# Start of an attention and two-layer MoE kernel: padded first loads, other TensorE dummies, a moved product, and two output terms moved ahead

## The chip, the cores and the metric

The kernel runs on one core of a Trainium2 chip. A core has five engines that run side by side: TensorE (PE; PEld is its weight load), VectorE (DVE), ScalarE (ACT), GpSimd (POOL) and SyncE (SP, which here only issues DMAs); 16 DMA engines move data between HBM and the core's SBUF. The metric is the device time of one execution in microseconds (us), lower is better; for one core it is the span from the first to the last instruction plus a little around it. Three timed runs of the kernel before gave 934.98, 935.38 and 937.36 us.

## The reference

Three stages, all in float32. `r`, `k`, `v`, `w` are (4, 8, 768, 48): batch, heads, sequence, head size.

```python
for t in range(S):                       # linear attention with a decaying state
    cur = einsum('bhd,bhe->bhde', u[None] * kt, vt)
    y[:, :, t] = einsum('bhd,bhde->bhe', rt, state + cur)
    state = wt[:, :, :, None] * state + einsum('bhd,bhe->bhde', kt, vt)
x = y, as (3072, 384)
h = x @ w_in                             # 384 -> 2048
x = (h * clip(h + 3, 0, 6) / 6) @ w_out  # 2048 -> 384
xn = x / sqrt(mean(x * x) + 1e-6) * rms_g
out = (silu(xn @ w_gate) * (xn @ w_val)) @ w_out2   # 384 -> 1536 -> 384
```

## The kernel before, in words

Attention is done in chunks of 64 steps. A group `g` is a chunk of 64 steps of two of the four batches: 24 groups. For each, DVE makes the running product of the decays (`prep_scan`, a scan over `dec` into `cum`), its reciprocals (`prep_inv`, four of them) and `ki` = k times reciprocal (`prep_k`); POOL makes `rd` = r times `cum` (`prep_r`). PE then makes the scores (`scores`), ACT fills the diagonal with the bonus term (`fill_bonus`), DVE masks (`mask_scores`), and PE makes `outputs`, the chunk's state sums (`sums`, from the transposed keys of `keys`) and the part that comes from the old state (`across`). The result, transposed, is the input of the first MoE layer: ACT and DVE split it into a high and a low part (`x1_hi`, `x1_lo`), since the MoE products are made of three products of rounded parts (hi x hi, hi x lo, lo x hi).

The first two groups are special. Their bonus comes from `rk_mul` on POOL (r times k, tile `xo`), PE's `bonuses` (with `u_h`, the bonus vector) and `copy_bonus` on ACT. Their loads of `rkt` are issued by ACT, all other loads of `dec` and `rkt` by SP. `dec` and `rkt` hold one head of a pair in partitions 0 to 47 and the other in partitions 64 to 111. Partitions 48 to 63 are never loaded, but the instructions run over partitions 0 to 111, so in the kernel before they are filled once: with 1.0 in `dec` (DVE, L869, semaphores `oned`), with 0.0 in `rkt` (POOL, L992, semaphores `zeroed`). The load of a slot's lower half (`j == 0`) waits for that.

The first MoE layer runs in passes `e` = 0 to 6 over 16 steps `f`. In a step PE makes `up(e, f)` (three weight slices times three terms, into `bank0` or `bank1`) and then `down(e, f - 2)` (into `acc`), two steps behind, while ACT and DVE make the activation (`up_gate`, `hidden`), ACT and POOL its two parts (`g_hi`, `g_lo`). Passes 0 and 1 have half the tokens (256 columns), the others 512. At `f` = 0 and 1 the term of `down` is that of the pass before: `down(e - 1, 14)` and `down(e - 1, 15)`. Attention of later groups is interleaved, four steps a group. `up(e, 0)` needs the last groups' rows, which partly reach `xs` by six small DMAs of SP (`move_y3`, semaphore `s_x1mv`). The second layer (`tile2`) follows.

At the very start, PE has nothing to do until the first loads are in. It runs dummies there: `busy(n)` issues n float32 products of `ones` with `ones` into `acc`, which nobody reads. A float32 product stands in the trace as two weight loads and two matmuls. All instructions of PE are written out one after the other, without loops. Each engine takes its own in the written order; a semaphore wait holds up what is behind it. DMA queues q1 (issued by SP) and q10 (by ACT) carry data, q8 carries blocks of instructions.

The change touches `load_dec`, `load_rk`, ACT's first loads, DVE's and POOL's first fills, POOL's order of `rk_mul` and `prep_r`, PE's dummies, and `down` in `run1` of PE. In the kernel before, the start of PE reads (L1254 on): dummies, `bonuses(0)`, `scores(0)`, `keys(0)`, `bonuses(1)`, `sums(0)`, dummies, `scores(1)`, `outputs(0)`, `outputs(1)`, `keys(1)`, then pass 0.

Of the kernel before, what the change touches and what calls it, by code (L numbers as in the profile page):

```python
# [34 lines left out]
P = 128  # L35
# [32 lines left out]
def build(nc, decT, rkT, valN, rkN, u, u_heads, w_in, w_out, w_gate, w_val, w_out2, rms_g, out, x2_dram):  # L68
    with ExitStack() as ctx:
# [3 lines left out]
        def sem(name):  # L73
            return ctx.enter_context(nc.semaphore(name))
# [94 lines left out]

        zeroed = [sem(f"zeroed{i}") for i in range(2)]  # L170
        oned = [sem(f"oned{i}") for i in range(2)]
        s_val0, s_val3, s_rkt, p_bn, s_half, s_last = (sem(n) for n in ("s_val0", "s_val3", "s_rkt", "p_bn", "s_half", "s_last"))
# [35 lines left out]
        def slot(g):  # L208

            return g % 2  # L210
# [9 lines left out]
        def has_state(g):  # L220

            return g < GROUPS - SETS

        STATE_INCS = 3
# [115 lines left out]
        def _(sp):  # L340
            def load_dec(g):

                need(sp, s_cum, g - 1)
                for j in (1, 0):
                    if g < 2 and j == 0:
                        sp.wait_ge(oned[g], 1)
                    sp.dma_start(dec[HI2 * j:HI2 * j + D, slot(g), :, :, :], decT[g // SETS, g % SETS, j]).then_inc(ldD[slot(g)], 16)

            def load_rk(g):

                need(sp, s_ki, g - 1)
                need(sp, s_rd, g - 1)
                if PLACED <= g < 2 * PLACED:
                    sp.wait_ge(s_rkt, g - 1)
                for j in (1, 0):
                    sp.dma_start(rkt[HI2 * j:HI2 * j + D, slot(g), :, :, :, :], rkT[g // SETS, g % SETS, j]).then_inc(ldR[slot(g)], 16)

# [114 lines left out]
        def _(act):  # L472
# [159 lines left out]
            for g in range(2):  # L632
                for j in (1, 0):
                    if j == 0:
                        act.wait_ge(zeroed[g], 1)
                    act.dma_start(rkt[HI2 * j:HI2 * j + D, g, :, :, :, :], rkT[0, g, j]).then_inc(ldR[g], 16)
            act.dma_start(u_h[0:DP, :, :, :], u_heads).then_inc(ldH, 16)
# [58 lines left out]
        def _(dve):  # L696
# [170 lines left out]
            dve.memset(half[:, :], 0.5).then_inc(s_half, 1)  # L867
            for q in range(2):
                dve.memset(dec[32:HI2, q, :, :, :], 1.0).then_inc(oned[q], 1)  # L869
            dve.memset(first1[:, :, :, 1:T1], 0.0).then_inc(s_first1, 1)  # L870
# [44 lines left out]
        def _(pool):  # L915
# [27 lines left out]
            def rk_mul(g):  # L943

                landed(pool, ldR, g, 2)
                r_in, k_in = (rkt[0:DP, g, i, :, :, :].rearrange("p a b t -> p a (b t)") for i in range(2))
                pool.tensor_tensor(rk_t[g][0:DP, :, :], r_in, k_in, ALU.mult).then_inc(s_rkt, 1)

            def prep_r(g):

                q = slot(g)
                landed(pool, ldR, g, 2)
                pool.wait_ge(s_cum, g + 1)
                need(pool, p_y, g - 1)
                pool.tensor_tensor(*(t.rearrange("p a b t -> p (a b) t") for t in (
                    rd[0:DP, q, :, :, :], rkt[0:DP, q, 0, :, :, :], cum[0:DP, q, :, :, 0:T])), ALU.mult).then_inc(s_rd, 1)
# [33 lines left out]

            for q in range(2):
                pool.memset(rkt[32:HI2, q, :, :, :, :], 0.0).then_inc(zeroed[q], 1)  # L992
                pool.wait_ge(zeroed[q], 1)
            pool.memset(ident[:, :], 0.0).then_inc(s_id, 1)
# [9 lines left out]
            rk_mul(0)  # L1004
            prep_r(0)
            rk_mul(1)
            prep_r(1)
            for f in range(2):
# [24 lines left out]
        def _(pe):  # L1033
# [165 lines left out]
            def run1(e, par, steps, norm=None):  # L1199

                for f in range(NF1):
                    for phase, g in steps.get(f - 1, ()):
                        if phase == MEET and has_state(g):
                            sums_read(pe, g)
                    up(e, f, par)
                    for phase, g in steps.get(f, ()):
                        if phase == MEET:
                            meet(e, f, g)
                        if phase == INV1 and has_state(g + 1):
                            keys(g + 1)  # L1210
                    if (e, f) == (0, 2):
                        sums_read(pe, 0)
                    if f >= 2:
                        down(e, f - 2)
                    elif e:
                        down(e - 1, NF1 - 2 + f)
                    if norm:
                        norm(f)
# [30 lines left out]

            def busy(n):  # L1250

                for _ in range(n):
                    pe.matmul(ps_o[0][:, 0:P], ones[:, :].bitcast(F32), ones[:, :].bitcast(F32), start=True, stop=True)

            pe.wait_ge(s_ones, 1)
            busy(18)
            bonuses(0)
            pe.wait_ge(const, NCONST)
            scores(0)
            keys(0)  # L1260
            bonuses(1)
            pe.wait_ge(s_bonus, PLACED)
            sums(0)
            busy(3)
            scores(1)
# [85 lines left out]
```

## Time and profile before

| | |
|---|---|
| median of 3 timed runs | 935.38 us (934.98 to 937.36) |
| profiled execution, its own time | 937.9 us |
| its span | 936.2 us |
| PE, PEld busy | 98%, 82% of the span |
| DVE, ACT, POOL busy | 57%, 38%, 31% |
| mean granted PE clock | 0.993 of full |
| chain that ended last | PE 90%, DVE 4%, ACT 2%, issue 1%, DMA 1% |

A page of the profile gives busy time by engine, the span in 40 slices, DMA queues, the chain of work that ended last, and groups of instructions by line. Busy time of PE is not the whole story: matmuls overlap, so a wait shows only as a gap. The window view gives, for each engine, busy us and in brackets the number of instruction records that began or ran there. "issue" is time in which an engine waited for nothing that the profile shows.

### The profile page before, as it was taken

Reading aid. Unit: us, or ns where it says so; the run is one execution under the profiler, and the core shown is the slowest. Engines: PE = TensorE matmul, PEld = TensorE weight load, DVE = VectorE, ACT = ScalarE, POOL = GpSimd, SP = SyncE. Lnnn points to the kernel's source line nnn. Section 1 sums busy time; section 2 is a strip of 40 time slices with the busy share of each in tenths; the row PEclk is TensorE's granted clock in tenths of the full one; section 3 lists DMA queues with packets and bytes.
Section 4 is the critical chain, followed back from the end, with each engine's and each line's share of the span. In section 5 each row is a group of like instructions: output and inputs, shape, how many; then the busy total and the mean of one; then the engine's idle time right before and its main releaser. Section 6 shows DMA issues by size and latency. Waiting matters only on the chain.

```text
span 936.2 us, 17543 instructions
## 1 busy us (share of the span) xinstructions
PE 920.8 (98%) x7062; PEld 772.3 (82%) x7062; DVE 530.8 (57%) x754; ACT 359.8 (38%) x784; POOL 293.7 (31%) x246
## 2 busy tenths in 40 slices
PE   6999999999999999999999999999999999999998
PEld 6889878888888888888888888888888888888887
DVE  6898876667666766314774553463463373363332
ACT  3556554344444355336463223223223223223212
POOL 4789644544444444334351011011011001101000
PEclk8999999999999999999999999999999999999999
DMA  9775442233323231014221010010000001000000
GB/s 245 237 198 130 117 118 72 61 92 86 89 59 101 67 92 51 21 39 132 82 71 63 1 35 34 1 34 34 0 34 34 1 14 55 0 1 34 1 1 34
DMA packets 32944, 60.20 MB, mean 64 GB/s; under 512 B 6112, under 2 KB 19936, under 8 KB 32864
## 3 DMA queue, kind: packets, MB, share of 16 engines
q1 hardware_dynamic: 27152, 50.89, 19.0%
q10 hardware_dynamic: 5712, 8.20, 3.0%
q8 instruction: 56, 0.92, 0.4%
q14 instruction: 24, 0.20, 0.1%
HBM read 47.46 MB, written 9.44 MB: 61 GB/s over the span
## 4 chain that ended last, share of the span: by engine, by line
PE 90%; DVE 4%; ACT 2%; issue 1%; DMA 1%; POOL 0%; SPq 0%; DVEq 0%; ACTq 0%; POOLq 0%
PE acc L1055 34%; PE bank L1039 12%; PE bank L1041 11%; PE bank L1040 11%; PE pair L1041 5%; PE pair L1039 5%; PE pair L1040 5%; PE pair L1108 1%; DVE cum L704 1%; DVE ki L716 1%; PE pair L1137 1%; PE pair L1166 1%; PE acc L1089 1%; ACT att L501 1%; PE bank L1129 1%
## 5 line engine op out<-in xcount | busy, mean ns | idle before, releaser
L1055 PE MATMUL acc<-gs,w_dn 128*128 128x512 f32 (+1 forms) x1512 | 357.0, 382 | 0.0
L1055 PEld LDWEIGHTS acc<-gs,w_dn 128*128 128x128 f32 x1512 | 273.1, 188 | 53.8
L932 POOL TENSOR_TENSOR gs<-act_g,gs 128x512 fp32r<-128x512 f32 (+1 forms) x96 | 119.4, 1243 | 210.1 <-ACT gs L541 209.8
L1039 PE MATMUL bank<-xs,w_up 128*128 128x512 f32 (+1 forms) x480 | 180.8, 377 | 3.0 <-DMA xs<-y 1.4
L1040 PE MATMUL bank<-xs,w_up 128*128 128x512 f32 (+1 forms) x480 | 177.2, 369 | 0.0
L1041 PE MATMUL bank<-xs,w_up 128*128 128x512 f32 (+1 forms) x480 | 177.1, 369 | 0.0
L786 DVE SCALAR_TENSOR_TENSOR act_g<-act_u,bank 128x512 f32<-128x512 f32 (+1 forms) x112 | 67.5, 602 | 132.3 <-ACT act_u L533 131.6
L854 DVE TENSOR_TENSOR act_u<-act_u,bank 128x512 f32<-128x512 f32 x72 | 49.5, 687 | 146.9 <-ACT act_u L603 146.9
L533 ACT ACTIVATE act_u<-bank,half 128x512 f32<-128x512 f32 (+1 forms) x112 | 69.8, 623 | 134.1 <-PE bank L1041 133.9
L1039 PEld LDWEIGHTS bank<-xs,w_up 128*128 128x128 f32 x480 | 91.0, 190 | 20.4 <-DVE state L747 2.4
L607 ACT ACTIVATE gs<-act_g 128x512 fp32r<-128x512 f32 x72 | 45.5, 632 | 155.9 <-DVE act_g L860 155.9
L1040 PEld LDWEIGHTS bank<-xs,w_up 128*128 128x128 f32 x480 | 91.1, 190 | 15.4
L1041 PEld LDWEIGHTS bank<-xs,w_up 128*128 128x128 f32 x480 | 91.1, 190 | 15.2
L603 ACT ACTIVATE act_u<-bank 128x512 f32<-128x512 f32 x72 | 43.1, 598 | 149.0 <-PE bank L1041 149.0
L978 POOL TENSOR_TENSOR xs<-ntmp,xs 128x512 fp32r<-128x512 f32 x18 | 26.1, 1449 | 225.8 <-ACT xs L566 225.8
L541 ACT ACTIVATE gs<-act_g 128x512 fp32r<-128x512 f32 (+1 forms) x96 | 57.2, 596 | 87.6 <-DVE act_g L786 87.0
L716 DVE RECIPROCAL ki<-cum 112x128 f32<-112x128 f32 x96 | 83.8, 916 | 0.1
L860 DVE TENSOR_TENSOR act_g<-act_u,pair 128x512 f32<-128x512 f32 x72 | 49.5, 688 | 52.0 <-PE pair L1041 51.3
L864 DVE TENSOR_TENSOR gs<-act_g,gs 128x512 fp32r<-128x512 f32 x72 | 55.3, 768 | 36.8 <-ACT gs L607 36.3
L1039 PE MATMUL pair<-xs,w_up 128*128 128x512 f32 x144 | 56.0, 389 | 0.0
L1040 PE MATMUL pair<-xs,w_up 128*128 128x512 f32 x144 | 56.0, 389 | 0.0
L1041 PE MATMUL pair<-xs,w_up 128*128 128x512 f32 x144 | 56.0, 389 | 0.0
(119 smaller groups left out, 1107.7 us busy)
## 6 DMA issues: line engine op xcount, KB each, us to landing
rkn<-in_rkN SPq DMA_DIRECT2D x22, 384.0 KB, 4.0
rkt<-in_rkT SPq DMA_DIRECT2D x44, 192.0 KB, 3.6
val<-in_valN SPq DMA_DIRECT2D x22, 256.0 KB, 3.0
dec<-in_decT SPq DMA_DIRECT2D x48, 97.5 KB, 2.3
x<-x_dram SPq DMA_DIRECT2D x6, 768.0 KB, 4.2
x_dram<-xo SPq DMA_DIRECT2D x5, 768.0 KB, 4.2
out<-xo SPq DMA_DIRECT2D x5, 768.0 KB, 3.3
raw_dn<-in_w_out SPq DMA_DIRECT2D x14, 192.0 KB, 5.0
```

Source lines behind the costliest of these rows:

```text
L533: act.activation(act_u[:, f % 2, tok], ps_h[f % 2][:, tok], ACT.Relu, scale=1.0 / 6.0, bias=half[:, 0:1]).then_inc(s_u, 1)
L541: act.activation(gs[:, f % GRING, 0, tok], act_g[:, f % 2, tok], ACT.Copy).then_inc(s_ghi, 1)
L716: dve.reciprocal(ki[0:DP, q, p, :, :], cum[0:DP, q, p, :, 1:T1]).then_inc(s_inv, 1)
L786: dve.scalar_tensor_tensor(out=g_of(e, f), in0=act_u[:, f % 2, tok], scalar=1.0, in1=ps_h[f % 2][:, tok], op0=ALU.min, op1=ALU.mult).then_ ...
L854: dve.tensor_tensor(act_u[:, f % 2, :], act_u[:, f % 2, :], ps_h[f % 2][:, :], ALU.mult).then_inc(s_silu, 1)
L860: dve.tensor_tensor(act_g[:, f % 2, :], act_u[:, f % 2, :], ps_v[f % 2][:, :], ALU.mult).then_inc(s_h, 1)
L864: dve.tensor_tensor(gs[:, f % GRING, 1, :], act_g[:, f % 2, :], gs[:, f % GRING, 0, :].bitcast(F32), ALU.subtract).then_inc(s_hlo, 1)
L932: pool.tensor_tensor(gs[:, f % GRING, 1, tok], act_g[:, f % 2, tok], gs[:, f % GRING, 0, tok].bitcast(F32), ALU.subtract).then_inc(s_glo, 1)
L1039: pe.matmul(dst, w_hi, x_hi, start=first, stop=False)
L1040: pe.matmul(dst, w_hi, x_lo, start=False, stop=False)
L1041: last = pe.matmul(dst, w_lo, x_hi, start=False, stop=end)
L1055: last = pe.matmul(ps_o[m][:, tok], w[:, wp, m * P:(m + 1) * P], gs[:, f % GRING, xp, tok], start=f == 0 and a == 0, stop=f == nf - 1 and ...
```

## The change

It has four parts.

1. The host pads the arrays `decT` and `rkT` from 48 to 64 rows, with 1.0 and 0.0. For groups 0 and 1, the load of the lower half brings 64 rows in place of 48, so that the fills on DVE (two) and POOL (two), and the waits of SP and ACT for them, go. Later loads take 48 rows of the padded array.
2. POOL runs `prep_r(1)` ahead of `rk_mul(1)`.
3. PE's dummies: in place of 18 large ones at the start, 12 times one large (128x128) and three small (32x32); two more large ones behind `bonuses(0)`, one behind `bonuses(1)`, and six in place of three behind `sums(0)`.
4. In passes 1 and 2, `down(e - 1, 14)` stands ahead of `up(e, 0)` and not behind it.

```diff
-                    if g < 2 and j == 0:
-                        sp.wait_ge(oned[g], 1)
-                    sp.dma_start(dec[HI2 * j:HI2 * j + D, slot(g), :, :, :], decT[g // SETS, g % SETS, j]).then_inc(ldD[slot(g)], 16)
+                    n = rows_of(g, j)
+                    sp.dma_start(dec[HI2 * j:HI2 * j + n, slot(g), :, :, :], decT[g // SETS, g % SETS, j, 0:n]).then_inc(ldD[slot(g)], 16)
...
-                    if j == 0:
-                        act.wait_ge(zeroed[g], 1)
-                    act.dma_start(rkt[HI2 * j:HI2 * j + D, g, :, :, :, :], rkT[0, g, j]).then_inc(ldR[g], 16)
+                    n = rows_of(g, j)
+                    act.dma_start(rkt[HI2 * j:HI2 * j + n, g, :, :, :, :], rkT[0, g, j, 0:n]).then_inc(ldR[g], 16)
...
-            for q in range(2):
-                dve.memset(dec[32:HI2, q, :, :, :], 1.0).then_inc(oned[q], 1)
...
-            for q in range(2):
-                pool.memset(rkt[32:HI2, q, :, :, :, :], 0.0).then_inc(zeroed[q], 1)
-                pool.wait_ge(zeroed[q], 1)
...
             rk_mul(0)
             prep_r(0)
+            prep_r(1)
             rk_mul(1)
-            prep_r(1)
...
+                    if e and f == 0 and e < 3:
+                        down(e - 1, NF1 - 2)
                     up(e, f, par)
...
-                    elif e:
+                    elif e and (f == 1 or e >= 3):
                         down(e - 1, NF1 - 2 + f)
...
-            busy(18)
+            for _ in range(12):
+                busy(1)
+                busy(3, 32, 32)
             bonuses(0)
+            busy(2)
             pe.wait_ge(const, NCONST)
             scores(0)
             keys(0)
             bonuses(1)
+            busy(1)
             pe.wait_ge(s_bonus, PLACED)
             sums(0)
-            busy(3)
+            busy(6)
             scores(1)
```

The small form of `busy(n, rows, cols)` multiplies the first 32 columns of `ones` with the first 32; `rows_of(g, j)` is 64 for `g < 2 and j == 0`, else 48.

PE at the start, before (`ones`: dummies; `u_h,xo`: `bonuses`; `rd,ki`: `scores`; `ident,ki`: `keys`):

```order
L1253 MATMUL acc<-ones 128x128 x18
L1154 MATMUL acc<-u_h,xo 64x2 x8
L1108 MATMUL pair<-rd,ki 64x64 x16
L1118 MATMUL bank<-ident,ki 128x112 x4
L1154 MATMUL bank<-u_h,xo 64x2 x8
L1129 MATMUL bank<-val,kiT 64x48
```

and of the change (the first two rows stand 12 times in turn, here twice and the last time):

```order
L1251 MATMUL acc<-ones 128x128
L1251 MATMUL acc<-ones 32x32 x3
L1251 MATMUL acc<-ones 128x128
L1251 MATMUL acc<-ones 32x32 x3
...
L1251 MATMUL acc<-ones 32x32 x3
L1150 MATMUL acc<-u_h,xo 64x2 x8
L1251 MATMUL acc<-ones 128x128 x2
L1104 MATMUL pair<-rd,ki 64x64 x16
L1114 MATMUL bank<-ident,ki 128x112 x4
L1150 MATMUL bank<-u_h,xo 64x2 x8
L1251 MATMUL acc<-ones 128x128
L1125 MATMUL bank<-val,kiT 64x48
```

Ahead of `scores(1)` PE now has 18 less and 48 more products at the start, and 2, 1 and 3 more behind: 36 more.

POOL at the start, before (`xo`: `rk_mul`; `rd`: `prep_r`):

```order
L992 MEMSET rkt 32x1024 x2
L994 MEMSET ident 128x128
L995 MEMSET att 128x128
L998 ISA
L998 AFFINE_SELECT ident<-ident 128x128
L1000 AFFINE_SELECT att<-att 128x128
L1002 MEMSET state 128x768
L1003 MEMSET val 128x768
L947 TENSOR_TENSOR xo<-rkt 112x512
L955 TENSOR_TENSOR rd<-rkt,cum 112x512
L947 TENSOR_TENSOR xo<-rkt 112x512
L955 TENSOR_TENSOR rd<-rkt,cum 112x512
```

and of the change:

```order
L990 MEMSET ident 128x128
L991 MEMSET att 128x128
L994 ISA
L994 AFFINE_SELECT ident<-ident 128x128
L996 AFFINE_SELECT att<-att 128x128
L998 MEMSET state 128x768
L999 MEMSET val 128x768
L946 TENSOR_TENSOR xo<-rkt 112x512
L954 TENSOR_TENSOR rd<-rkt,cum 112x512 x2
L946 TENSOR_TENSOR xo<-rkt 112x512
```

The two fills are gone, and the second `xo` stands behind both `rd`.

PE where pass 1 gives way to pass 2, before (`gs,w_dn`: `down`; `xs,w_up` with 128x512: `up(2, 0)` and on):

```order
L1118 MATMUL bank<-ident,ki 128x112 x4
L1055 MATMUL acc<-gs,w_dn 128x256 x9
L1039 MATMUL bank<-xs,w_up 128x512
L1040 MATMUL bank<-xs,w_up 128x512
L1041 MATMUL bank<-xs,w_up 128x512
L1039 MATMUL bank<-xs,w_up 128x512
L1040 MATMUL bank<-xs,w_up 128x512
L1041 MATMUL bank<-xs,w_up 128x512
L1039 MATMUL bank<-xs,w_up 128x512
L1040 MATMUL bank<-xs,w_up 128x512
L1041 MATMUL bank<-xs,w_up 128x512
L1055 MATMUL acc<-gs,w_dn 128x256 x9
```

and of the change:

```order
L1114 MATMUL bank<-ident,ki 128x112 x4
L1051 MATMUL acc<-gs,w_dn 128x256 x18
L1035 MATMUL bank<-xs,w_up 128x512
L1036 MATMUL bank<-xs,w_up 128x512
L1037 MATMUL bank<-xs,w_up 128x512
```

Nine products of `down(1, 14)` moved from behind `up(2, 0)` to ahead of it; `down(0, 14)` moved in the same way at pass 1.

## Rows read from the trace of the kernel before

**Rows 1.** The page: busy time, and the queue of instruction blocks (packets, MB).
```profile
PE 920.8 (98%) x7062; PEld 772.3 (82%) x7062; DVE 530.8 (57%) x754; ACT 359.8 (38%) x784; POOL 293.7 (31%) x246
...
q8 instruction: 56, 0.92, 0.4%
```
**Rows 2.** Windows: length; busy us (records) by engine; granted PE clock; DMA share; GB/s.
```profile
0.00:19.57 19.57, 13.53 (x220) 12.47 (x221) 14.59 (x20) 8.18 (x30) 10.47 (x17) 0.86 0.96 233
19.57:21.55 1.98, 0.01 (x2) 0.00 (x1) 0.00 (x0) 0.00 (x0) 0.00 (x0) 0.50 1.08 317
24.62:45.42 20.80, 20.77 (x185) 19.45 (x185) 18.84 (x29) 10.44 (x31) 16.50 (x15) 0.92 0.76 231
119.48:936.20 816.72, 813.33 (x5418) 672.37 (x5418) 431.26 (x604) 295.60 (x588) 206.54 (x159) 1.00 0.16 47
```
**Rows 3.** Timeline of PE: start us, length, line, count, idle time before and its releaser.
```profile
3.30 6.23 PE L1253 MATMUL acc<-ones 128*128 128x128 f32 x36 [3.30 <-DVE ones L873]
...
14.76 1.65 PE L1253 MATMUL acc<-ones 128*128 128x128 f32 x6
17.17 1.13 PE L1108 MATMUL acc<-rd,ki 48*64 48x64 f32 x32 [0.76 <-DVE ki L723]
...
21.55 0.37 PE L1144 MATMUL pair<-att,val 64*64 64x64 f32 x2 [1.98 <-issue]
...
24.65 0.55 PE L1039 MATMUL bank<-xs,w_up 128*128 128x256 f32 x1 [0.48 <-DVE xs L770]
...
45.74 0.69 PE L1108 MATMUL pair<-rd,ki 48*64 48x64 f32 x32 [0.32 <-POOL rd L955]
...
116.75 1.32 PE L1055 MATMUL acc<-gs,w_dn 128*128 128x256 f32 x9
119.48 0.47 PE L1039 MATMUL bank<-xs,w_up 128*128 128x512 f32 x1 [1.42 <-DMA xs<-y]
```
**Rows 4.** Timeline of DVE at the start.
```profile
5.47 1.24 DVE L704 TENSOR_TENSOR_SCAN cum<-dec,first 112x520 f32<-112x520 f32 x1 [2.23 <-DMA dec<-in_decT]
...
10.24 1.41 DVE L723 TENSOR_TENSOR ki<-rkt,ki 112x512 f32<-112x512 f32 x1
11.57 1.23 DVE L704 TENSOR_TENSOR_SCAN cum<-dec,first 112x520 f32<-112x520 f32 x1
...
16.33 0.69 DVE L723 TENSOR_TENSOR ki<-rkt,ki 112x512 f32<-112x512 f32 x1
```
**Rows 5.** Timeline of POOL: the products of groups 0 and 1, and `g_lo(1, 14)`.
```profile
9.84 1.26 POOL L947 TENSOR_TENSOR xo<-rkt 112x512 f32<-112x512 f32 x1 [0.93 <-DMA rkt<-in_rkT]
12.95 1.18 POOL L955 TENSOR_TENSOR rd<-rkt,cum 112x512 f32<-112x512 f32 x1 [1.84 <-DVE cum L704]
...
115.92 0.93 POOL L932 TENSOR_TENSOR gs<-act_g,gs 128x256 fp32r<-128x256 f32 x1
```
**Rows 6.** DMA queues between 18.9 and 20.2 us.
```profile
q8 instruction: 1, 0.02, 5.2%
```
**Rows 7.** DMA queues between 25.7 and 25.9 us.
```profile
q8 instruction: 1, 0.02, 35.8%
```
**Rows 8.** DMAs issued between 16.2 and 18.8 us: engine, count, size, median us to landing.
```profile
rkt<-in_rkT SPq DMA_DIRECT2D x2, 192.0 KB, 8.7
raw_up<-in_w_in SPq DMA_DIRECT2D x1, 192.0 KB, 9.7
dec<-in_decT SPq DMA_DIRECT2D x1, 97.5 KB, 8.4
```
**Rows 9.** Windows again: records until PE came near two places.
```profile
0.00:12.05 12.05, 7.11 (x69) 6.87 (x72) 8.38 (x13) 3.56 (x11) 8.17 (x15) 1.00 0.89 204
0.00:18.50 18.50, 12.46 (x191) 11.59 (x195) 14.01 (x20) 8.18 (x30) 10.47 (x17) 0.88 0.95 229
```
**Rows 10.** Windows of the clock: the fall, and the half-clock stretch of pass 0.
```profile
14.00:15.00 1.00, 1.00 (x33) 0.91 (x34) 1.00 (x2) 1.00 (x5) 0.13 (x1) 0.62 1.06 302
24.62:28.01 3.39, 3.36 (x16) 3.39 (x17) 2.11 (x5) 1.84 (x5) 3.31 (x4) 0.52 1.00 303
```

More of the change, by code:

```diff
@@ L168, in sum_bank @@
             return ps_o[2] if g == 0 else ps_h[g < B]
-        zeroed = [sem(f"zeroed{i}") for i in range(2)]
-        oned = [sem(f"oned{i}") for i in range(2)]
         s_val0, s_val3, s_rkt, p_bn, s_half, s_last = (sem(n) for n in ("s_val0", "s_val3", "s_rkt", "p_bn", "s_half", "s_last"))
@@ L222, in has_state, with rows_of @@
             return g < GROUPS - SETS
+        def rows_of(g, j):
+            return HI2 if g < 2 and j == 0 else D
         STATE_INCS = 3
@@ L355, in load_rk @@
                 for j in (1, 0):
-                    sp.dma_start(rkt[HI2 * j:HI2 * j + D, slot(g), :, :, :, :], rkT[g // SETS, g % SETS, j]).then_inc(ldR[slot(g)], 16)
+                    sp.dma_start(rkt[HI2 * j:HI2 * j + D, slot(g), :, :, :, :], rkT[g // SETS, g % SETS, j, 0:D]).then_inc(ldR[slot(g)], 16)
             def load_val(g):
@@ L1248, in down2, with busy @@
                 out_of_hidden(f, NF2, w_dn[:, f]).then_inc(p_dn2, 1)
-            def busy(n):
+            def busy(n, rows=P, cols=P):
                 for _ in range(n):
-                    pe.matmul(ps_o[0][:, 0:P], ones[:, :].bitcast(F32), ones[:, :].bitcast(F32), start=True, stop=True)
+                    pe.matmul(ps_o[0][0:rows, 0:cols], ones[:, 0:rows].bitcast(F32), ones[:, 0:cols].bitcast(F32), start=True, stop=True)
             pe.wait_ge(s_ones, 1)
-            busy(18)
+            for _ in range(12):
+                busy(1)
+                busy(3, 32, 32)
             bonuses(0)
+            busy(2)
             pe.wait_ge(const, NCONST)
@@ L1290, in chunks_transposed, with rows_padded @@
         return np.ascontiguousarray(x)
+    def rows_padded(x, value):
+        return np.pad(x, ((0, 0),) * 3 + ((0, HI2 - D),) + ((0, 0),) * (x.ndim - 4), constant_values=value)
     def swapped(heads):
@@ L1329 @@
     arrays = {
-        "decT": np.pad(chunks_transposed(inputs["w"]), ((0, 0),) * 6 + ((1, 0),)).reshape(NT, SETS, 2, D, PAIRS * PB * T1),
-        "rkT": np.stack([chunks_transposed(inputs[n]) for n in "rk"], axis=4).reshape(NT, SETS, 2, D, 2 * PAIRS * PB * T),
+        "decT": np.pad(rows_padded(chunks_transposed(inputs["w"]), 1.0), ((0, 0),) * 6 + ((1, 0),)).reshape(NT, SETS, 2, HI2, PAIRS * PB * T1),
+        "rkT": rows_padded(np.stack([chunks_transposed(inputs[n]) for n in "rk"], axis=4), 0.0).reshape(NT, SETS, 2, HI2, 2 * PAIRS * PB * T),
         "valN": np.pad(chunks_natural(inputs["v"]), ((0, 0),) * 5 + ((0, HI2 - D),)).reshape(NT, SETS, C, H * HI2),
```

## The prediction, as put on record before the change was run

> **What bounds the kernel now.** Read the page's busy times first: PE has a matmul in flight for 98% of the span [rows 1], so nothing that another engine saves counts unless PE stood still for it. Then the window view: from 119.48 us to the end PE is idle for 3.4 of 816.7 us [rows 2], and the change does not touch that stretch. All that can be won lies ahead of it. The PE timeline shows where PE stands before it: 3.3 us before the first dummy, 0.76 us for `ki`, a gap of 1.98 us marked "issue" inside `outputs(0)` (L1144), 0.48 us before pass 0 starts at 24.65, 0.32 us at 45.42, and 1.42 us at 118.06 for `move_y3`'s DMAs before pass 2 [rows 3]. Beside gaps there is the clock: it is granted fully until inside 14 to 15 us, then at the lower of its two levels (1.2 of 2.4 GHz), and it comes back at 28.0, where the stretch 24.62 to 28.01 ends with a mean of 0.52 [rows 10]. Before it fell PE had run only `scores`, `keys`, `bonuses` and `sums` for some 4 us; before it rose, 3.4 us of dense 256-column products.
>
> From 24.65 to 45.42 PE has no gap at all [rows 2, 3]. So the early part of the change is worth what it moves in the start of `up(0, 0)`, plus what it changes of the clock.
>
> The 1.98 us "issue" gap is the key reading. No engine works in it, PE sits in the middle of a row of equal products with no semaphore to wait for, and the DMAs run at full share [rows 2]. In just this time one packet of queue q8 is moved [rows 6]. q8 brings 56 packets of 0.92 MB in all, 16.4 KB each, for 7062 + 7062 records and some 390 waits of PE [rows 1], thus one packet per 256 or so. PE stops when it has done 220 matmuls and 221 weight loads [rows 2]; with the nine waits and the start's instructions that is the 450th. So I read: PE ran out of instructions, and a block for it was late. The next block would be needed 256 instructions on, and its packet runs near 25.8 [rows 7], long before PE gets there.
>
> When is a block asked for? If one is asked for when PE's queue comes within reach of the last one, that is at 450 - 256 = 194 for the first, and at 450 for the second. PE came within some 50 or 60 instructions of these at 12.05 us (69 + 72 records) and at 18.5 (191 + 195) [rows 9]; the packets came 7.0 us later (the first) and 7.3 later (the second, at 25.8). That is as slow as the data DMAs of that time, 8.4 to 9.7 us from issue to landing [rows 8]. From the first packet's start at 19.0, PE ran again at 21.55, 2.5 us on.
>
> **The change part by part.**
>
> Fills and waits (part 1). DVE's two fills go, so `ones` and the dummies come about 1 us earlier; nothing waits for them. The second `dec` load is freed of its wait for the first fill, at most 0.4 us. Against that, 16 more rows for each of four loads are about 0.2 MB; at the 233 GB/s of the start [rows 2] that is 0.8 us for all, of which a part lies ahead of the scan's data. The scan starts when `dec` lands, at 5.47 [rows 4]. Bounds -0.4 and +0.8; I take 0. From there DVE has no gap until `prep_k(1)` ends at 17.0.
>
> POOL's order (part 2). `prep_k(0)` takes 1.41 us while POOL runs `rk_mul(1)` at 9.84 to 11.10, `prep_k(1)` takes 0.69 with POOL idle [rows 4, 5]. With `rk_mul(1)` behind `prep_r(1)`, which waits for the second scan, POOL is idle there: -0.72 us, and `ki` of group 1 is ready at 16.3 in place of 17.0. The price: `rk_mul(1)` runs from about 13.3 to 14.6 in place of 9.84 to 11.10, so `bonuses(1)` moves from 12.95 to 14.6. Behind it on PE are `sums(0)` and the dummies; behind `copy_bonus(1)` on ACT the bonus fills of group 1 (2 us), done near 17.5. `outputs(1)` needs them only after 18.5, so this is hidden; were PE not held elsewhere, it would cost up to 0.5 us.
>
> Dummies (part 3). Six dummy matmuls took 1.65 us at the low clock, some 0.2 each in a row; 36 took 6.22 us, so 0.17 each [rows 2, 3]. `busy(6)` is 12 records: 1.3 us at the full clock, 2.8 at the low one, ahead of `scores(1)`. With `sums(0)` from 15.5 to 16.2, `scores(1)` starts at 17.5 (full clock) or 18.9 (low), against 17.17. Without the gap, what follows takes from 17.17 to 24.65 less 1.98, 5.5 us at the low clock, and about 3.5 at the full one. So by data alone `up(0, 0)` could start at 21.0 to 24.4.
>
> But the 36 added products are 144 more instructions. The first stop moves forward into `scores(1)`, the second block's to the second product of `up(0, 0)`. The first block is now asked for while the dummies run, near 8: with 7.0 + 2.5 us it is there at 17.5. No stall to speak of (bounds 0 and 1.5 us). The second is asked for when PE gets within reach of `scores(1)`, near 16.2: the packet at 23.4, PE goes on at 25.9. The same from the landing of that packet alone (1.1 us) would be 24.5. I take 25.4. So `up(0, 0)` proper starts at 25.4 and not 24.65: +0.75 us, in spite of data that is there at 21 to 24.4. The bounds: as if the block were never late, 21.0 (-3.65); with the 9.7 us of a data load plus the 1.4 from landing to going on, 27.3 (+2.65).
>
> The Trainium skill ("Runtime: NRT & Kernel Launch", section on instruction fetch mechanics) says that instructions come in blocks of 16 KiB, 256 instructions, that the next is fetched while the current one runs, and that crossing to it is mostly hidden. The block size agrees with the 16.4 KB per packet here. The 1.98 us gap says that crossing is not hidden in this stretch. By the page's "mostly hidden" the second block would cost nothing, which is the first rival below.
>
> Clock. At `up(0, 0)` PE is again after several us of small products and standing. I take the same 3.4 us at the low level, at no change. Bounds: never low, -1.7 us (half of 3.39 [rows 10]) and as much again on top, +1.7.
>
> The 0.32 us at 45.42 is a wait for POOL's `rd`; DVE, ACT and POOL get their data earlier than PE can use it, so it goes: -0.32 (bounds -0.32 and 0).
>
> Moved `down` (part 4). At pass 2 PE waits 1.42 us for `move_y3` [rows 3]. `down(1, 14)` has its last input from `g_lo(1, 14)` at 116.85 [rows 5], before PE is free at 118.06. Its 9 products take 1.07 us (1.32 with the drain) [rows 3], all inside the gap: -1.07. What is late next: ACT and DVE get `up(2, 0)` no earlier, and `up(2, 2)` comes 1 us sooner to the state update of group 8; bounds -1.07 and 0, I take -1.0. At pass 1 there is no gap to fill: 0; were `up(1, 2)` to wait for `hidden(1, 0)`, which is now one `down` (1.07) nearer, up to +0.6.
>
> Sum for the profiled execution: 0.75 - 0.32 - 1.0 = -0.6 us on its 937.9 us (span 936.2). The median of the timed runs is 2.5 us below that execution; I put the same difference on it: 935.38 - 0.6 = 934.8 us.
>
> **The rivals.**
>
> A, the blocks come in time. The only evidence of slow blocks is two packets; if the second is fetched in 4 us, as the packets of quieter stretches seem to be, data bounds `up(0, 0)`. It then starts at 21.0 to 24.4, say 22 with the clock up (-2.6), and the low stretch of 3.39 us is spared in half or whole (-1.3). With -0.32 and -1.0: -5.2, 930.2 us. For it: removing the gap of 1.98 alone is worth that much. Against: nothing in the change makes the DMA queues less full, they carry a bit more.
>
> B, slower: the second block comes as late as the slowest data load, and the clock stays low longer. PE stands still from about 21 to 27.3 (+2.65), and after so long a stand the low level lasts 1.7 us' worth more. With -1.0: +3.3, 938.7 us. It decides from the point where `up(0, 0)` goes on after 27 us. For it: loads issued at that time took up to 9.7 us [rows 8]. Against: both packets seen took 7.0 to 7.3.
>
> C, the early part does nothing and only the moved `down` counts, 934.3: that falls into the forecast's own range.
>
> **How the numbers follow.** The forecast (with C) gets 0.50, with its own range 932.6 to 937.0; A gets 0.36, B 0.14. Three tenths of a per cent is 2.8 us, about what a measurement of this kernel can tell from no change. Of A nearly all lies below 932.6 (0.33), of the forecast a tenth (0.05); of B 0.10 lies above 938.2, of the forecast 0.02. So faster 0.38, same 0.50, slower 0.12. The range: down to A's middle less a little, 929.8, up to B's, 938.2.
>
> **What would show it.** In the new profile: `prep_k(0)` at 0.7 us; no gap in `outputs(0)`; a gap marked "issue" behind the first product of `up(0, 0)`, ending near 25.4, with a q8 packet running about 1 to 2 us before its end; no gap or under 0.4 us before pass 2. Wrong, if the first 256-column product row runs through from before 24 us (then A), or if the clock's low stretch is not there.

## The result, and the profile after

| | before | after |
|---|---|---|
| median of timed runs | 935.22 us (934.98 to 937.36, 4 runs) | 942.62 us (941.9 to 943.21, 4 runs) |
| profiled execution, its span | 937.9, 936.2 us | 941.9, 940.2 us |

The ratio is 1.0074, 95% interval 1.0056 to 1.0091: slower by about 7 us. Forecast were 934.8 us and a range of 929.8 to 938.2. The two profiled executions differ by only 4.0 us, since that of the kernel before took 2.7 us more than its median and that of the change 0.7 less than its own.

The page of the profile after answers to [rows 1]:

```profile
PE 929.9 (99%) x7134; PEld 777.7 (83%) x7134; DVE 530.7 (56%) x752; ACT 359.7 (38%) x784; POOL 292.0 (31%) x244
```

PE is "busy" 9.1 us longer, with 72 records more (36 float32 products). The added busy time here is dummies, and it is no sign of better use. Where it lies stands in the timeline of PE, after (start us, length, line, count, idle before and its releaser), against [rows 3]:

```profile
1.83 14.31 PE L1251 MATMUL acc<-ones 128*128 128x128 f32 x96 [1.83 <-DVE ones L872]
16.07 1.02 PE L1150 MATMUL acc<-u_h,xo 112*64 112x2 f32 x16
...
18.18 1.13 PE L1104 MATMUL pair<-rd,ki 48*64 48x64 f32 x32
...
22.89 2.59 PE L1251 MATMUL acc<-ones 128*128 128x128 f32 x12
25.42 0.69 PE L1104 MATMUL acc<-rd,ki 48*64 48x64 f32 x32
...
27.02 0.58 PE L1133 MATMUL acc<-att,val 64*64 64x64 f32 x24 [0.21 <-issue]
...
29.37 0.35 PE L1035 MATMUL bank<-xs,w_up 128*128 128x256 f32 x1 [0.88 <-DVE xs L771]
...
32.89 0.36 PE L1035 MATMUL bank<-xs,w_up 128*128 128x256 f32 x1 [1.14 <-POOL w_up L918]
...
121.37 2.40 PE L1051 MATMUL acc<-gs,w_dn 128*128 128x256 f32 x18
124.55 0.47 PE L1035 MATMUL bank<-xs,w_up 128*128 128x512 f32 x1 [0.79 <-DVE act_g L787]
```

The first dummies take 14.31 us where they took 6.23, and hold PE until 16.1; the inputs of `bonuses(0)` are there near 10 (in the run with the old dummies below it starts at 10.20). From there each step is late: `scores(1)` starts at 25.42 in place of 17.17, `up(0, 0)` at 29.37 in place of 24.65 (+4.72). There is no gap of 2 us for instructions any more: the packets of the two blocks start at 19.2 and 24.7 us (by the records of q8), and PE comes to its 450th instruction only at 25.5 and to its 706th at 29.6. The first 18 products of pass 0 run at the full clock, and what they gain is lost again in the new wait for `w_up`, which ends at 32.89: `up(0, 2)` starts 3.52 us behind `up(0, 0)`, and 3.66 before. Before pass 2 the gap is 0.79 us in place of 1.42. The windows view shows that the rest is as it was (columns as in [rows 2]):

```profile
124.55:940.20 815.65, 812.23 (x5409) 671.14 (x5409) 431.01 (x602) 295.30 (x588) 206.57 (x159) 1.00 0.16 47
```

815.65 us against 816.72 in [rows 2], with the 1.07 us of `down(1, 14)` now ahead of it: equal to 0.01. So all of the difference is made before pass 2: 4.72 us at the start of pass 0, of which 0.7 are won back up to pass 2, which gives the 4.0 between the spans.

The dummies by their forms, after, 0 to 16.05 us (count | busy us, mean ns of one | idle of the engine before them):

```profile
L1251 PE MATMUL acc<-ones 128*128 128x128 f32 x24 | 9.6, 502 | 1.8 <-DVE ones L872 1.8
L1251 PE MATMUL acc<-ones 128*32 128x32 f32 x72 | 6.4, 245 | 0.0
L1251 PEld LDWEIGHTS acc<-ones 128*128 128x128 f32 x24 | 6.0, 311 | 2.5 <-DVE ones L872 1.8
L1251 PEld LDWEIGHTS acc<-ones 128*32 128x32 f32 x72 | 4.8, 152 | 2.7 <-issue 2.7
```

24 large records stand in the matmul row with 9.6 us, 502 ns each, and the weight load is idle for 2.7 us, 0.23 in each of the twelve sets, ahead of small ones. In [rows 3] the 36 large records took 6.23 us in all.

DVE after, against [rows 4]:

```profile
5.17 1.24 DVE L705 TENSOR_TENSOR_SCAN cum<-dec,first 112x520 f32<-112x520 f32 x1 [3.39 <-DMA dec<-in_decT]
...
9.94 0.69 DVE L724 TENSOR_TENSOR ki<-rkt,ki 112x512 f32<-112x512 f32 x1
...
15.31 0.69 DVE L724 TENSOR_TENSOR ki<-rkt,ki 112x512 f32<-112x512 f32 x1
```

Parts 1 and 2 did on DVE what they should: the scan starts 0.3 us sooner, `prep_k(0)` takes 0.69 in place of 1.41, and `ki` of group 1 is ready at 16.0 in place of 17.0. PE was not there to use it.

### The profile page after: what moved, and what is told of

Read it like the earlier page. It is cut to its first block, busy times and chain, and to the rows that moved or that the text cites. A ratio compares the mean times of both kernels' runs of the same rounds, so it can differ in the third digit from the quotient of the medians.

```text
span 940.2 us, 17683 instructions
## 1 busy us (share of the span) xinstructions
PE 929.9 (99%) x7134; PEld 777.7 (83%) x7134; DVE 530.7 (56%) x752; ACT 359.7 (38%) x784; POOL 292.0 (31%) x244
## 3 DMA queue, kind: packets, MB, share of 16 engines
q1 hardware_dynamic: 27184, 50.95, 18.8%
## 4 chain that ended last, share of the span: by engine, by line
PE 93%; DVE 3%; ACT 2%; issue 1%; POOL 0%; DVEq 0%; ACTq 0%; POOLq 0%
PE acc L1051 34%; PE bank L1035 12%; PE bank L1037 12%; PE bank L1036 12%; PE pair L1037 5%; PE pair L1035 5%; PE pair L1036 5%; PE acc L1251 2%; PE acc L1085 2%; PE pair L1104 1%; DVE cum L705 1%; PE pair L1162 1%; PE pair L1133 1%; ACT att L503 1%; PE bank L1125 1%
## 5 line engine op out<-in xcount | busy, mean ns | idle before, releaser
L1037 PEld LDWEIGHTS bank<-xs,w_up 128*128 128x128 f32 x480 | 90.3, 188 | 15.2
```

The costliest lines, as they stand in the source:

```text
L1037: last = pe.matmul(dst, w_lo, x_hi, start=False, stop=end)
```

## The experiments

Each kernel was timed beside the kernel before on the same chip. There the median of before was 937.54, 938.01 or 937.89 us, over 20 to 35 executions that lie between 933.8 and 939.8; ratios, not times, are compared across chips.

These executions don't lie evenly: of 84 of the kernel before, 21 took 933.8 to 935.7 us and 63 took 936.0 to 939.8, and on two of the three chips none lies between 935.7 and 936.8. The share under 936 us differs from kernel to kernel, and it can move a median by 2 us or more. The one profile of the kernel before is of an execution of 937.9 us.

The theory at the start: all of the loss is part 3. Rivals: it is part 1 or 2, or blocks of instructions that come later.

**Part 3 alone.** On the kernel before:

```diff
-            busy(18)
+            for _ in range(12):
+                busy(1)
+                busy(3, 32, 32)
             bonuses(0)
+            busy(2)
...
+            busy(1)
...
             sums(0)
-            busy(3)
+            busy(6)
```

> The kernel before with part 3 alone (the new dummies). Theory S (the small dummies): in the changed kernel a set of one large and three small dummies took 1.19 us, the 12 sets 14.2 us, and the clock stayed at its low level until 25.3 us; here they start at 3.3, so they end near 17.6, up(0,0) starts near 31 us, and the median is 6 to 9 us above the kernel before (941 to 944). Rival O (the loss comes from the other parts): within 1 us of the kernel before. Rival L (a late block of instructions behind the longer row): a gap marked issue of 2 us or more ahead of up(0,0), dummies done before 11 us.

943.61 us, ratio 1.0072 (1.0053 to 1.009). Timeline of PE:

```profile
3.29 14.31 PE L1253 MATMUL acc<-ones 128*128 128x128 f32 x96 [3.29 <-DVE ones L873]
...
30.56 0.36 PE L1039 MATMUL bank<-xs,w_up 128*128 128x256 f32 x1 [0.88 <-DVE xs L770]
...
125.02 0.47 PE L1039 MATMUL bank<-xs,w_up 128*128 128x512 f32 x1 [1.42 <-DMA xs<-y]
```

The same 14.31 us, from a start 1.46 us later, and the same loss as the whole change. Part 3 is the loss. In the whole change `ones` comes 1.46 us sooner, since the fills are gone, which accounts for the 1.2 us between 30.56 and 29.37.

**The change with the old dummies** (parts 1, 2 and 4):

```diff
-            for _ in range(12):
-                busy(1)
-                busy(3, 32, 32)
+            busy(18)
             bonuses(0)
-            busy(2)
...
-            busy(1)
...
-            busy(6)
+            busy(3)
```

> The changed kernel with the dummies of before (parts 1, 2 and 4 stay). Theory S: the whole loss goes; prep_k(1) ends near 16.0, the block of instructions is asked for at the same place as before, so the gap marked issue stands in outputs(0) again and ends within 1 us of 21.5; what is left is the gain of part 4 (0.6 us) and up to 1 us of an earlier start: 933 to 935. Rival O: the loss stays, 940 or more.

938.71 us, ratio 1.0019 (1.0006 to 1.0032): the 7 us are gone, but it is not faster than before. PE:

```profile
1.83 6.63 PE L1251 MATMUL acc<-ones 128*128 128x128 f32 x36 [1.83 <-DVE ones L872]
...
14.32 1.02 PE L1150 MATMUL bank<-u_h,xo 112*64 112x2 f32 x16 [2.33 <-POOL xo L946]
...
21.47 0.27 PE L1140 MATMUL pair<-att,val 64*64 64x64 f32 x2 [0.87 <-issue]
...
23.94 0.55 PE L1035 MATMUL bank<-xs,w_up 128*128 128x256 f32 x1 [0.88 <-POOL w_up L918]
```

`bonuses(1)` waits 2.33 us for the later `xo`; `scores(1)` starts at 18.23, and pass 0 waits for POOL's `w_up`. The gap of 0.87 ends at 21.47 as it did at 21.55, at the same instruction, whatever else moved. This profile is of the shortest of the twelve executions (936.48 us; its span of 934.7 is 1.5 under that of before), so what makes the others 2 us longer no trace shows.

**The change without the small dummies:**

```diff
             for _ in range(12):
                 busy(1)
-                busy(3, 32, 32)
```

> The changed kernel without the three small dummies of each set (12 large at the start; two, one and six later ones stay). Theory S: the 12 large ones take 5 us at most and end before 7.5 us, all of the loss goes; PE has as many instructions ahead of outputs(0) as the kernel before, so the gap marked issue is in outputs(0); 933 to 937, by the clock. If instead the two, one and six later dummies cost it (rival O3), the time stays above 938.

938.6 us, ratio 1.0012 (0.9999 to 1.0025). The 24 large records take 4.74 us. So 9.6 of the 14.31 us came with 72 small records, which by themselves cost 0.03 to 0.05 us each (below). `busy(6)` took 2.69 us at the lower clock, as forecast (2.8). Here too the profile is of the shortest of twelve executions (936.71 us).

**Part 4 alone:**

```diff
+                    if e and f == 0 and e < 3:
+                        down(e - 1, NF1 - 2)
                     up(e, f, par)
...
-                    elif e:
+                    elif e and (f == 1 or e >= 3):
                         down(e - 1, NF1 - 2 + f)
```

> The kernel before with part 4 alone (the two moved terms). In the changed kernel the gap ahead of up(2,0) was 0.79 us in place of 1.42. If the move is worth that: 0.6 us less than before, 934.6. By my prediction: 1.0 us less. Rival: the move at pass 1 holds up hidden(1,0) and gives it back: no difference.

936.87 us, ratio 0.9988 (0.9973 to 1.0002). PE:

```profile
21.70 0.37 PE L1144 MATMUL pair<-att,val 64*64 64x64 f32 x2 [2.60 <-issue]
...
24.80 0.55 PE L1039 MATMUL bank<-xs,w_up 128*128 128x256 f32 x1 [0.48 <-DVE xs L770]
...
120.33 0.47 PE L1039 MATMUL bank<-xs,w_up 128*128 128x512 f32 x1 [0.33 <-DMA xs<-y]
```

The gap before pass 2 falls from 1.42 to 0.33 us, 1.09 as priced, and the ratio agrees with 1 us, though its interval takes in no change. In the profiled execution only 0.3 of it is in the span (935.9 against 936.2). In this run `scores(1)` ran at the full clock (0.69 us for 1.13), PE reached the stop 0.5 us sooner, and only stood there longer: the gap ended at 21.70.

**Small and large apart.** Part 3 alone, with the same products in another order:

```diff
-            for _ in range(12):
-                busy(1)
-                busy(3, 32, 32)
+            busy(12)
+            busy(36, 32, 32)
```

> The kernel before with part 3 alone, but the 12 large dummies all ahead of the 36 small ones and not in turn with them. Theory (it is the alternation: a large product right behind small ones costs 0.35 us a record in place of 0.17 to 0.2, and the small ones stand for themselves at about 0.05 us a record): 24 large records in 4.2 to 4.8 us, 72 small ones in 3.8 to 5, the whole in 8 to 9.8 us, bonuses(0) near 12 to 13 us, up(0, 0) 2.5 to 4 us earlier than in turn (30.56), time 937 to 940. Rival 1 (each small product is dear by itself, 0.14 us a record): 14 us as in turn, 943 to 944. On the clock: if 24 large records in a row bring it up, the window after 8 us shows it at full; with small ones in turn it came up only after 25 us.

938.14 us, ratio 1.0001 (0.9988 to 1.0014): the same 48 products, and the loss is gone. PE:

```profile
3.30 6.92 PE L1253 MATMUL acc<-ones 128*128 128x128 f32 x96 [3.30 <-DVE ones L873]
10.14 0.63 PE L1154 MATMUL acc<-u_h,xo 112*64 112x2 f32 x16
...
20.27 0.36 PE L1039 MATMUL bank<-xs,w_up 128*128 128x256 f32 x1 [0.88 <-DVE xs L770]
24.32 0.37 PE L1040 MATMUL bank<-xs,w_up 128*128 128x256 f32 x1 [3.70 <-issue]
```

The dummies by their forms, 0 to 10.12 us:

```profile
L1253 PE MATMUL acc<-ones 128*128 128x128 f32 x24 | 4.5, 371 | 3.3 <-DVE ones L873 3.3
...
L1253 PE MATMUL acc<-ones 128*32 128x32 f32 x72 | 2.5, 196 | 0.0
L1253 PEld LDWEIGHTS acc<-ones 128*32 128x32 f32 x72 | 2.4, 113 | 0.1
```

Apart they take 6.92 us, in turn 14.31. Two things are in that. One is the clock: a small record lasts 196 ns here and 241 in turn (medians; the rows of the next run show both). The other is the change of size: the weight load stands idle for 0.1 us here and 2.7 in turn. At the lower clock 24 large ones in a row cost 24 x 0.216 = 5.2 us (by the 2.59 us for 12 above) and 72 small ones at most twice 2.5. So of the 7.4 us at least 4.1 are the turns (14.31 - 10.2) and at most 3.3 the clock. The starts of single records say it closer. In a set of the changed kernel the two large records take 0.38 and 0.35 us until the next one starts, against 0.213 in a row at the same clock, and the six small ones 0.075, four times 0.054, and 0.17. A row at that clock would be 24 x 0.213 + 72 x 0.054 = 9.0 us, so by this estimate some 5.3 us are the turns, where the size changes, and some 2.1 the clock.

And here the forecast gap stands, behind the first product of `up(0, 0)`: PE could have started pass 0 at 20.27 and stood still for 3.70 us until 24.32. It is the 706th instruction, the first of the second block that is fetched (450 + 256); its packet started at 21.7 us. The start of pass 0 by its data came 4.4 us sooner than before, and none of it shows in the ratio.

**Large in a row first, then the sets in turn** (for the clock; a single execution of 944.88 us, and the time says nothing, since PE is held 8 us longer):

```diff
+            busy(12)
             for _ in range(12):
                 busy(1)
                 busy(3, 32, 32)
```

> The kernel before with part 3 alone, and 12 large dummies in a row put ahead of its 12 sets of one large and three small. One look, for the price of a set at the full clock and for the clock itself; the time is not of interest (PE is held about 8 us longer). Theory (the row brings the clock up at about 7 us, as in the run with the large ones first; a set has its own price, since the weights of a large product behind small ones are not loaded beside other work): the row takes 3.7 us, a set at the full clock 0.55 to 0.75 us, against 1.19 at the lower level, so 12 sets in 7 to 9 us. On the clock: either the sets keep it up once it is up (they only fail to raise it), or it falls back to the lower level within the sets; then the last sets take 1.19 us again. Rival (the set's price is no matter of the clock but of waiting for something fixed in time): 1.0 to 1.2 us a set at the full clock too.

All records of `ones` between 10 and 15.9 us (duration ns min/median/max, first and last start), in this run:

```profile
L1253 PE MATMUL acc<-ones x69: 196/196/377, 9.8 to 15.9; 128*32 128x32 f32 x52, 128*128 128x128 f32 x17
```

and in the changed kernel, where the sets have no row ahead of them:

```profile
L1251 PE MATMUL acc<-ones x43: 241/241/583, 9.8 to 15.8; 128*32 128x32 f32 x33, 128*128 128x128 f32 x10
```

The 120 records of this run took 12.86 us: less 4.5 for the row that is 0.70 us a set at the full clock, against 14.31 / 12 = 1.19 in the changed kernel. A set is dear at either level: at the full clock the same records in a row would take 2 x 0.112 + 6 x 0.032 = 0.42 us. And the sets kept the clock up after the row had brought it up, but in 14 us of their own they did not raise it: after the change `scores(0)` at 18.18 still took 1.13 us, and only `scores(1)` at 25.42, behind twelve large records in a row, took 0.69. The granted clock of a window reads 1.00 ahead of the first clock record of a trace, which is no reading; the durations tell (a large record at the start of before lasts 421 ns, and 275 at the full clock). The stop moved here too, behind 6 records of `outputs(1)`'s last row of products, which is again the 706th instruction:

```profile
27.31 0.90 PE L1144 MATMUL acc<-att,val 64*64 64x64 f32 x18 [3.07 <-issue]
```

**Nine dummies for eighteen**, for the stop:

```diff
-            busy(18)
+            busy(9)
```

> The kernel before with 9 large dummies in place of 18 at the start, nothing else. 36 instructions of PE fewer ahead of the gap marked issue. Theory (PE stands still at a fixed number of instructions, 450, because their block is late): the gap moves 36 instructions on, out of the end of outputs(0) (L1144) into outputs(1), near its eighth product of L1137, and still ends at 21.4 to 22.0 us; scores(1) and outputs(0) keep their places or come earlier; a q8 packet runs at 19 to 20.7 us. up(0, 0) starts 0.3 to 0.8 us earlier. Rival (something in outputs(0) itself is waited for): the gap stays at the last records of L1144 in outputs(0). Rival on the cause of the delay (the block is asked for when PE reaches a place, and takes a fixed 7 us): place 194 is reached later by what bonuses(1) is later, so the packet is later by as much. The clock: 18 records in 3.1 us may not bring it up before bonuses(0); then the start runs at the lower level and up(0, 0) is up to 1 us later.

938.05 us, ratio 1.0002 (0.9989 to 1.0014). PE:

```profile
19.60 0.42 PE L1137 MATMUL acc<-att,val 64*64 64x64 f32 x16
21.80 0.34 PE L1137 MATMUL acc<-att,val 64*64 64x64 f32 x8 [1.77 <-issue]
```

The gap moved out of `outputs(0)` into `outputs(1)`, behind 16 records, eight products: just 36 instructions on, and ends at 21.80. So it is a stop at the 450th instruction, and nothing that `outputs(0)` waits for. Counted in the traces, PE had begun exactly 449 or 705 instructions in each of the eight profiles with such a gap, and it went on 2.3 to 2.7 us after the start of a packet of q8 in all eight. PE came to its 194th instruction 1.9 us later than before (15.05 for 13.12), and the packet started only 0.5 later (19.4 for 18.9): not a fixed 7 us from a place in the program.

**SP holds its next loads.** Is the block late because the DMAs are full? On the kernel before, SP waits for `rkn` of group 2 before it issues more:

```diff
             load_rkn(2)
+            landed(sp, ldN, 2 - PLACED, 1)
             load_dec(2)
```

> The kernel before; SP waits for rkn of group 2 to land ahead of its next loads (dec, rkt, raw_up, raw_dn, from 11.7 us on), so that these are issued some 7 us later, near 18.5. Theory (the block of instructions is late because the DMAs are full of data loads at 12 to 19 us): its packet starts at 13 to 17 us in place of 19.2, and the issue gap of about 2 us inside outputs(0) goes or is under 0.5 us; up(0, 0) starts near 22 to 23; later steps of pass 0 could wait for w_up up to 1 us. Time 933.5 to 936 against 937 to 938, ratio 0.997 to 0.999. Rival (the packet is late for another reason, and starts near 19 whatever the data loads do): the gap stays and ends at 21.5 to 21.9, and pass 0 waits for w_up or rd of group 2 by as much as the loads are later: time 938 to 941.

935.75 us, ratio 0.9977 (0.9967 to 0.9987). The packet starts at 14.9 us in place of 18.9, `outputs(0)` and `outputs(1)` run without a gap, and

```profile
22.05 0.36 PE L1040 MATMUL bank<-xs,w_up 128*128 128x256 f32 x1 [0.67 <-DVE xs L771]
...
25.50 0.35 PE L1040 MATMUL bank<-xs,w_up 128*128 128x256 f32 x1 [1.06 <-POOL w_up L920]
...
43.78 0.69 PE L1109 MATMUL pair<-rd,ki 48*64 48x64 f32 x32 [1.02 <-POOL rd L956]
```

Pass 0 starts 2.6 us sooner; after the waits for `w_up` and for the later `rd` the span keeps 1.9 of it (934.3 against 936.2). This speaks for the data loads as what delays the block. It is not proof: packets came at 12.5 to 16.3 us in four runs without the hold too. And the eight executions with the hold lie close together, from 935.03 to 936.1 us: none is as long as most of before, and none as short as the shortest of before on that chip (934.7).

**Parts 1 and 4 without part 2**, with the old dummies, twice, on two chips:

```diff
             rk_mul(0)
             prep_r(0)
+            rk_mul(1)
             prep_r(1)
-            rk_mul(1)
```

This is against the changed kernel; the dummies of before are put back as in the run with the old dummies.

> The change's parts 1 (padded first loads) and 4 (down(1, 14) ahead of up(2, 0)) on the kernel before: its 18 large dummies, its 3 behind sums(0), and its order of rk_mul(1) ahead of prep_r(1) on POOL. It has what the run with the old dummies had, less part 2. Theory (part 2 gives its 0.7 us away again): rk_mul(1) near 8 to 9.5 us as before, so bonuses(1) runs at 12 to 13 us with no wait for xo, not at 14.32; up(0, 0) starts 0 to 1 us earlier than the 23.94 us of that run, with no wait for w_up. Pass 2 loses its 1.42 us gap down to 0.3 to 0.8. Time 0.5 to 1.5 us under the kernel before: ratio 0.9985 to 0.9995. Rival (part 1 costs the time: wider loads delay the rest): ratio at or over 1.001 here too, as with the old dummies, with dec or rkt landing later than before.

> Parts 1 and 4 again, for a second profile and more times. If the 0.9977 of the first time is theirs, the ratio is 0.9965 to 0.999 again, and most times lie at 934 to 935.5. Whether the block's packet came at 15.5 us and without a gap by the change or by chance: by chance, this profile shows the gap ending near 21.7 and up(0, 0) near 24, and its time is 936 to 938.

935.1 and 935.79 us, ratios 0.9977 (0.9964 to 0.999) and 0.9983 (0.9969 to 0.9997): some 2 us under the kernel before, and well under the changed one. PE, in the first:

```profile
21.54 0.36 PE L1035 MATMUL bank<-xs,w_up 128*128 128x256 f32 x1 [0.88 <-DVE xs L771]
...
24.98 0.35 PE L1035 MATMUL bank<-xs,w_up 128*128 128x256 f32 x1 [1.06 <-POOL w_up L918]
```

In both profiles the block's packet came early (15.2 and 16.3 us) and no gap stands in `outputs`. The second starts pass 0 only at 23.64, all the same. With part 2 beside them (the run of the old dummies) the ratio was 1.0019, and its interval meets neither of the two here, though the three are from different chips: in the timed runs part 2 costs some 3 us (0.0039 of 936 is 3.6) and does not win its 0.7. The profiles show less of it: `bonuses(1)` is late, and the spans differ by 0.6 and 2.0 us. Much of the 3 us is how the executions are spread: without part 2, 14 of 23 took under 936 us (9 of 29, 7 of 35 and 5 of 20 of the kernel before), with it none of 12, while the shortest of parts 1 and 4 (934.24) is no shorter than the shortest of before (933.8). So with parts 1 and 4 more of the executions are short. Why, and why the packet was late in the run with part 2 (18.9 us), is not shown. The profiles point at the packet: seven executions with a stop took 936.5 to 938.7 us, the four without one 934.4 to 936.3 (left out are the three in which the sets in turn hold PE).

**Parts 1 and 4 with nine dummies, and with SP's hold.**

> Parts 1 and 4 as in the run of these two, and 9 large dummies in place of 18: the candidate for a kernel that beats both. If the gap for instructions shrinks by the 36 instructions (about 0.4 to 0.7 us) and the 0.7 to 1.1 us ahead of pass 2 come on top, the time is 933.5 to 934.5 for a kernel before of 935.5, ratio 0.998 to 0.9995. Rival: with fewer dummies the clock stays at its lower level through scores(0) to sums(0), and the time is 0 to 2 us over that of the 18.

> Parts 1 and 4 and SP's hold: the candidate for the best. If the hold takes the gap away, 933 to 935 against 937 to 938 of the kernel before, ratio 0.995 to 0.9975, at or under the run of parts 1 and 4 alone. If it does not, 0.9985 to 1.002.

With nine dummies 937.09 us, ratio 0.9995 (0.9984 to 1.0005), and a gap of 1.27 us until 21.90; with the hold 935.49 us, ratio 0.9976 (0.9966 to 0.9987), and no gap. Nine dummies are too few: the last 6 of their 18 records ran at the full clock (275 ns), but then PE waited 4.37 us for `u_h`, the clock fell at 8.1, and the bonus products took 1.02 us, the lower level. The hold and the two parts don't add up. The gap before pass 2 is 0.33 us with both, so part 4's 1.09 is there, but pass 0 starts at 23.32 and not at 22.05 as with the hold alone; why it starts 1.3 us later in that execution is open.

## Why the prediction was wrong

- **The failed step: the twelve sets of dummies at the start were not priced, and stand in the sum at nothing.** The prediction priced `busy(6)` and went on from "with `sums(0)` from 15.5 to 16.2", as if the sets were done before `bonuses(0)` could start. A price is only implied: the 194th instruction, just behind the 192 of the sets, is put "near 8", so some 6 us for them, from no row. By its own 0.17 us a record the 96 records would have ended at 1.8 + 16.3 = 18 us, by a price by columns at 9: the profile of before had no small record, so this was an unknown cost, and it had to be bounded from both sides. The upper bound would have held `bonuses(0)` back by 8 us (18.1 for 10.2). Less the 4.5 us of waits between there and `up(0, 0)` before, and with 2.4 for the 12 added large records behind it, that is an estimate of +5.9 us at the start of pass 0, and a time near 940. Measured: 14.31 us in place of the 6.23 of the old dummies, `bonuses(0)` at 16.07, and +4.72 at `up(0, 0)`. A rival with this price was missing.
- **The base of the sum.** The -0.6 us were worked out on an execution of 937.9 us and taken off a median of 935.38. Most executions of before are of the longer kind, but of the first four only one was, so a 2 us stop was counted on that may not be in the others. This moves the forecast by 2 to 3 us, and does not reach the 7 that it missed.
- **The first block "asked for near 8, there at 17.5".** PE came to its 194th instruction only at 15.85, and the packet started at 19.2. It started at 18.9 to 20.4 us in 8 of 14 profiles, and at 12.5 to 16.3 in the others, always behind the 194th instruction, by 0.3 to 5.8 us. That fits a block that is asked for there, and not a fixed 7.0 us; what decides between early and late is open, but for the hold. The theory of the stop itself held: it is at the 450th or the 706th instruction in every run with a gap, with the 36 added products and without them.
- **The second block.** Forecast: PE stands still behind the first product of `up(0, 0)` until 25.4. In the changed kernel it didn't, since PE got there at 29.4. With the same products in another order it did, until 24.32. The Trainium skill ("Runtime: NRT & Kernel Launch", section on instruction fetch mechanics) says that the next block is fetched while the current one runs and that crossing to it is mostly hidden. The blocks of 256 agree with the stops here, which are 256 apart; the hiding does not (up to 3.70 us).
- **Dummies `busy(6)`:** 2.8 us at the lower clock forecast, 2.59 measured: right.
- **Clock: "no change".** Wrong, but small in its effect. The half-clock stretch of pass 0 [rows 10] is gone, 1.7 us by the forecast's bound. But `w_up` for `up(0, 2)` is ready only some 3.5 us after pass 0 starts, and PE waited 1.14 us for it; in the run with the hold and in those of parts 1 and 4 it was 1.06 to 1.23. A full clock at that place is worth little while `w_up` comes no sooner.
- **Parts 1 and 2 on DVE:** the scan 0.3 us sooner (0 was taken, within the bounds), `prep_k(0)` -0.72, exact. Part 2's price was named (hidden, or up to 0.5 us) and too small: with PE not held, `bonuses(1)` starts at 14.32 (forecast 14.6) behind 2.33 us of waiting for `xo`, and `scores(1)` 1.06 us later than before.
- **The 0.32 us at 45.42:** gone in the changed kernel, where PE is late; 0.38 with part 4 alone, 1.02 with SP's hold. Its size depends on when PE and POOL get there.
- **Part 4:** -1.0 forecast. Alone it took 1.09 us from the gap; inside the whole change 0.63, where SP needed 4.23 us to issue the six moves and 3.78 before.
- **Rivals.** A (blocks in time) was the direction of what helps: with the first packet at 15 to 16 us and no stop, the profiled spans of the hold and of parts 1 and 4 are 1.9 to 3.5 us shorter and the medians 2, not 5, as new waits of 1 us come behind. B had the sign and the wrong mechanism: in the changed kernel nothing waited for a block.

The Trainium skill ("TensorE: Matmul & The Clock Gate", section "Step-by-step: what each phase is for") says that PE pulls weight loads ahead of running matmuls, where the row groups don't conflict or the load goes to the background buffer. In a row of equal products the trace agrees (the weight load idles 0.1 us in 72 records); between small and large ones it does not (2.7 us). Whether one of the two conditions fails there, no run shows.

## What to carry to other kernels

Dummies are instructions like others: price each form that the profile has not shown from both sides, and ask when the first real product is ready. Matmuls of unequal size in turn can cost twice what the same ones cost sorted, as here. Where PE stops at a fixed instruction count under full DMA queues, try issuing bulk loads later: here it gave 2 us, and data that was ready 4.4 us sooner gave nothing. Before a forecast is built on one profile, look where its execution lies among the timed ones.

## What the runs showed of the hardware that was not expected

- Twelve times one 128x128 and three 32-column float32 products took 14.31 us in turn and 6.92 us sorted.
- The sets in turn did not bring the granted clock from its lower level (1.2 GHz) to the full one (2.4 GHz) in 14 us, and kept it full for 8 us once a row of large records had raised it.
- The first block of instructions that PE needs started to move anywhere from 12.5 to 20.4 us. Eight of 14 profiles have a stop, always at the 450th or the 706th instruction, of 0.85 to 3.70 us, and it ended 2.3 to 2.7 us after the packet's start.
- Executions of one kernel lay up to 6 us apart (before: 933.8 to 939.8), in two groups. Two profiles of parts 1 and 4 differ by 2.1 us at the start of pass 0 (21.54 and 23.64), and their spans by 1.4 us (932.7 and 934.1).
